# One even order of two-tile steps for TensorE, ScalarE and VectorE, and one threshold for two tiles, in thresholded attention followed by two feed-forward blocks

### What is the reference?

```python
def _attn_ref(q, k, v, tau):            # q, k, v: (4, 8, 576, 64), f32
    scale = 1.0 / np.sqrt(q.shape[-1])
    scores = scale * np.matmul(q, k.transpose(0, 1, 3, 2))
    thresh = np.max(scores, axis=-1, keepdims=True) - tau
    scores = np.where(scores >= thresh, scores, -1000000000.0)
    scores = scores - np.max(scores, axis=-1, keepdims=True)
    attn = np.exp(scores)
    attn = attn / (np.sum(attn, axis=-1, keepdims=True) + 1e-09)
    return np.matmul(attn, v)
# then, on the 2304 x 512 result:
#   h = x @ w_in (512 x 2048); g = h * tanh(softplus(h)); x = g @ w_out
#   out = ((x @ w_a) * (x @ w_b)) @ w_out2     (512 x 1536 and back)
```

### Which lines change?

TensorE's list for two pairs is put into one repeating order: the scores of a tile, transpositions, the scores of the next tile, values, transpositions. ScalarE's list is put into the matching order: two exponentials in a row, then evacuations and splits. VectorE computes the thresholds of two tiles in one instruction, after both row maxima, and the mask waits for one count per two tiles. The reciprocals move: the early ones of an even pair stand behind the two masks of their step, the late ones of an even pair stand behind the masks of the step before the one in which they stood; the other two stay where they were. No arithmetic changes. The second halves of the two lists, for the odd pair, are changed in the same way and left out here.

```diff
@@ -280,46 +280,46 @@
                 transpose(m - 1, 0)
                 score(m, 3)
                 values(m - 2, 1)
+                values(m - 2, 2)
                 transpose(m - 1, 1)
                 score(m, 4)
+                transpose(m - 1, 2)
                 score(m, 5)
-                values(m - 2, 2)
-                transpose(m - 1, 2)
+                values(m - 2, 3)
+                transpose(m - 1, 3)
+                transpose(m - 1, 4)
                 score(m, 6)
-                transpose(m - 1, 3)
+                transpose(m - 1, 5)
                 score(m, 7)
-                values(m - 2, 3)
-                transpose(m - 1, 4)
-                transpose(m - 1, 5)
+                values(m - 2, 4)
+                transpose(m - 1, 6)
+                transpose(m - 1, 7)
                 score(m, 8)
-                transpose(m - 1, 6)
+                transpose(m - 1, 8)
                 score(m + 1, 0)
-                values(m - 2, 4)
-                transpose(m - 1, 7)
-                transpose(m - 1, 8)
+                values(m - 1, 0)
...
@@ -528,53 +528,53 @@
 
                 evacuate(m - 2, 9)
                 exp_tile(m, 0)
-                split_hi(m + 1, 0, 0)
                 exp_tile(m, 1)
                 evacuate(m - 2, 10)
-                split_hi(m + 1, 1, 0)
+                split_hi(m + 1, 0, 0)
+                evacuate(m - 1, 0)
                 exp_tile(m, 2)
-                evacuate(m - 1, 0)
                 exp_tile(m, 3)
                 evacuate(m - 1, 1)
+                split_hi(m + 1, 1, 0)
+                split_hi(m + 1, 0, 1)
+                evacuate(m - 1, 2)
                 exp_tile(m, 4)
-                split_hi(m + 1, 0, 1)
                 exp_tile(m, 5)
-                evacuate(m - 1, 2)
+                evacuate(m - 1, 3)
+                evacuate(m - 1, 4)
                 split_hi(m + 1, 1, 1)
+                evacuate(m - 1, 5)
                 exp_tile(m, 6)
-                evacuate(m - 1, 3)
                 exp_tile(m, 7)
-                evacuate(m - 1, 4)
-                evacuate(m - 1, 5)
-                exp_tile(m, 8)
                 evacuate(m - 1, 6)
-                exp_tile(m + 1, 0)
                 x_out(m - 2)
-                split_hi(m + 2, 0, 0)
                 evacuate(m - 1, 7)
                 evacuate(m - 1, 8)
+                exp_tile(m, 8)
+                exp_tile(m + 1, 0)
+                evacuate(m - 1, 9)
...
@@ -697,13 +697,12 @@
                 dve.tensor_reduce(nmax[:, n % 2:n % 2 + 1], S[n % 2][:, :, 0:HALF], AX.XY, ALU.max,
                                   negate=True).then_inc(s_max, 1)
 
-            def threshold(p, t):
+            def thresholds(p, t):
                 if p >= PAIRS:
                     return
                 n = TILES * p + t
-                dve.wait_ge(s_max, n + 1)
-                dve.tensor_scalar(thr[:, n % 2:n % 2 + 1], nmax[:, n % 2:n % 2 + 1], -1.0, tau_sb[:],
-                                  ALU.mult, ALU.subtract).then_inc(s_thr, 1)
+                dve.wait_ge(s_max, n + 2)
+                dve.tensor_scalar(thr[:], nmax[:], -1.0, tau_sb[:], ALU.mult, ALU.subtract).then_inc(s_thr, 1)
 
             def mask(p, t):
 
@@ -711,7 +710,7 @@
                     return
                 n = TILES * p + t
                 dve.wait_ge(s_exp, n + 1)
-                dve.wait_ge(s_thr, n + 1)
+                dve.wait_ge(s_thr, n // 2 + 1)
                 if p > 1 and t == 0:
                     dve.wait_ge(s_T, GROUPS * (p - 2) + 7)
                 elif p > 1 and t == 5:
@@ -730,19 +729,20 @@
                 part = slice(4, TILES) if late else slice(0, 4)
                 dve.reciprocal(rinv[:, p % 2, part], den[:, p % 2, part]).then_inc(s_rinv, 1)
 
-            def two_tiles(p, t, of=None, late=0):
+            def two_tiles(p, t, first=None, then=None, last=None):
 
                 a, b = (p, t), (p, t + 1) if t + 1 < TILES else (p + 1, 0)
                 row_max(*a)
-                threshold(*a)
-                if of is not None and late:
-                    inverse(of, late)
+                if first is not None:
+                    inverse(*first)
                 row_max(*b)
-                threshold(*b)
-                if of is not None and not late:
-                    inverse(of, late)
+                thresholds(*a)
+                if then is not None:
+                    inverse(*then)
                 mask(*a)
                 mask(*b)
+                if last is not None:
+                    inverse(*last)
 
             for i in range(2):
                 dve.memset(q_t[i][:, ZERO_A:BQ].bitcast(f32), 0.0).then_inc(s_zero, 1)
@@ -760,14 +760,14 @@
                               ALU.subtract).then_inc(s_loA, 1)
             dve.wait_ge(s_tau, 16)
             for m in range(0, PAIRS, 2):
-                two_tiles(m, 0, m - 1, 1)
+                two_tiles(m, 0, first=(m - 1, 1))
                 two_tiles(m, 2)
-                two_tiles(m, 4, m, 0)
+                two_tiles(m, 4, last=(m, 0))
                 two_tiles(m, 6)
-                two_tiles(m, 8)
-                two_tiles(m + 1, 1, m, 1)
+                two_tiles(m, 8, last=(m, 1))
+                two_tiles(m + 1, 1)
                 two_tiles(m + 1, 3)
-                two_tiles(m + 1, 5, m + 1, 0)
+                two_tiles(m + 1, 5, then=(m + 1, 0))
                 two_tiles(m + 1, 7)
             inverse(PAIRS - 1, 1)
```

More of the change, by code:

```diff
@@ L282, in two_pairs @@
                 values(m - 2, 1)
+                values(m - 2, 2)
                 transpose(m - 1, 1)
                 score(m, 4)
+                transpose(m - 1, 2)
                 score(m, 5)
-                values(m - 2, 2)
-                transpose(m - 1, 2)
+                values(m - 2, 3)
+                transpose(m - 1, 3)
+                transpose(m - 1, 4)
                 score(m, 6)
-                transpose(m - 1, 3)
+                transpose(m - 1, 5)
                 score(m, 7)
-                values(m - 2, 3)
-                transpose(m - 1, 4)
-                transpose(m - 1, 5)
+                values(m - 2, 4)
+                transpose(m - 1, 6)
+                transpose(m - 1, 7)
                 score(m, 8)
-                transpose(m - 1, 6)
+                transpose(m - 1, 8)
                 score(m + 1, 0)
-                values(m - 2, 4)
-                transpose(m - 1, 7)
-                transpose(m - 1, 8)
+                values(m - 1, 0)
+                transpose(m - 1, 9)
+                transpose(m - 1, 10)
                 score(m + 1, 1)
-                transpose(m - 1, 9)
+                transpose(m, 0)
                 score(m + 1, 2)
-                values(m - 1, 0)
-                transpose(m - 1, 10)
+                values(m - 1, 1)
+                transpose(m, 1)
                 score(m + 1, 3)
-                transpose(m, 0)
+                transpose(m, 2)
                 score(m + 1, 4)
-                values(m - 1, 1)
+                values(m - 1, 2)
+                transpose(m, 3)
                 score(m + 1, 5)
-                transpose(m, 1)
+                transpose(m, 4)
                 score(m + 1, 6)
[L312 to L316, removed]
+                values(m - 1, 3)
                 transpose(m, 5)
                 transpose(m, 6)
+                score(m + 1, 7)
+                transpose(m, 7)
                 score(m + 1, 8)
-                values(m - 1, 3)
                 values(m - 1, 4)
-                transpose(m, 7)
                 transpose(m, 8)
@@ L552, in two_pairs @@
                 x_out(m - 2)
-                split_hi(m + 2, 0, 0)
                 evacuate(m - 1, 7)
                 evacuate(m - 1, 8)
+                exp_tile(m, 8)
+                exp_tile(m + 1, 0)
+                evacuate(m - 1, 9)
+                evacuate(m - 1, 10)
+                split_hi(m + 2, 0, 0)
+                evacuate(m, 0)
                 exp_tile(m + 1, 1)
+                exp_tile(m + 1, 2)
+                evacuate(m, 1)
                 split_hi(m + 2, 1, 0)
-                evacuate(m - 1, 9)
@@ L559, in two_pairs @@
-                exp_tile(m + 1, 2)
-                evacuate(m - 1, 10)
+                evacuate(m, 2)
                 exp_tile(m + 1, 3)
-                evacuate(m, 0)
                 exp_tile(m + 1, 4)
+                evacuate(m, 3)
                 split_hi(m + 2, 0, 1)
-                evacuate(m, 1)
+                split_hi(m + 2, 1, 1)
+                evacuate(m, 4)
                 exp_tile(m + 1, 5)
-                split_hi(m + 2, 1, 1)
-                evacuate(m, 2)
                 exp_tile(m + 1, 6)
-                evacuate(m, 3)
@@ L571, in two_pairs @@
-                evacuate(m, 4)
                 evacuate(m, 5)
+                evacuate(m, 6)
+                evacuate(m, 7)
                 exp_tile(m + 1, 7)
-                evacuate(m, 6)
                 exp_tile(m + 1, 8)
```

(1 more changed line is left out.)

### Where does the old version spend its time?

One profiled execution on the slowest core, in us unless ns is written; L12 is line 12 of the kernel. 1 busy time (PEld: TensorE's weight loads), 2 busy tenths in 40 slices (PEclk: granted clock), 3 DMA queues, 4 the chain that ended last, 5 costly groups with the idle time before them and its releaser, 6 DMA issues.

```text
span 1223.6 us, 18558 instructions
## 1 busy us (share of the span) xinstructions
PE 1144.9 (94%) x6648; PEld 1033.6 (84%) x6648; DVE 717.4 (59%) x1447; ACT 556.5 (45%) x1083; POOL 336.6 (28%) x370
## 2 busy tenths in 40 slices
PE   4799999999878899999999998999999999999998
PEld 3566666666667799999999998999999999999997
DVE  5788887888479987878878799232121121221211
ACT  3677777777645554445454455432112121121211
POOL 4778888887346300000000023640000000000000
PEclk9999999999989999999999999999999999999999
DMA  5323424320223200000000012320000000000000
GB/s 137 78 63 87 98 53 99 83 67 23 89 69 88 77 1 1 0 0 0 0 0 0 0 38 59 112 70 27 1 1 26 0 26 0 0 26 0 26 1 26
DMA packets 32043, 47.44 MB, mean 39 GB/s; under 512 B 5872, under 2 KB 15088, under 8 KB 31984
## 3 DMA queue, kind: packets, MB, share of 16 engines
q1 hardware_dynamic: 31504, 46.09, 14.8%
q10 hardware_dynamic: 480, 0.59, 0.2%
HBM read 41.94 MB, written 4.72 MB: 38 GB/s over the span
## 4 chain that ended last, share of the span: by engine, by line
PE 73%; DVE 15%; issue 6%; ACT 4%; DMA 1%; POOL 1%; SPq 1%; DVEq 0%; ACTq 0%; POOLq 0%
PE AB L331 4%; PE OB L399 4%; PE BB L333 4%; PE OB L398 4%; PE AB L333 4%; PE AB L332 4%; PE BB L332 4%; PE BB L331 4%; PE OB L397 4%; PE HB L332 4%; PE YB L331 4%; PE HB L331 4%; PE HB L333 4%; PE YB L333 4%; PE YB L332 4%
## 5 line engine op out<-in xcount | busy, mean ns | idle before, releaser
L906 POOL TENSOR_TENSOR W<-stage,W 128x512 fp32r<-128x512 f32 x63 | 92.5, 1485 | 405.8 <-ACT W L465 405.8
L849 DVE TENSOR_TENSOR bc<-AB,bc 128x384 f32<-128x384 f32 x72 | 40.1, 558 | 264.6 <-ACT bc L663 264.6
L663 ACT ACTIVATE bc<-BB 128x384 f32<-128x384 f32 x72 | 35.3, 490 | 262.7 <-PE BB L333 259.8
L331 PE MATMUL HB<-x_hi,W 128*128 128x384 f32 x384 | 131.9, 343 | 16.5 <-POOL W L906 16.5
L331 PE MATMUL YB<-g_hi,W 128*128 128x384 f32 x384 | 130.1, 339 | 6.1 <-DVE g_lo L775 6.0
L477 ACT ACTIVATE e_sb<-S,nmax 128x576 f32<-128x576 f32 x144 | 106.9, 742 | 57.0 <-DVE nmax L697 56.9
L697 DVE TENSOR_REDUCE nmax<-S 128x1 f32<-128x576 f32 x144 | 108.7, 755 | 39.1 <-PE S L229 23.6
L332 PE MATMUL HB<-x_lo,W 128*128 128x384 f32 x384 | 130.4, 340 | 0.0
L333 PE MATMUL HB<-x_hi,W 128*128 128x384 f32 x384 | 130.1, 339 | 0.0
L333 PE MATMUL YB<-g_hi,W 128*128 128x384 f32 x384 | 129.9, 338 | 0.0
L332 PE MATMUL YB<-g_lo,W 128*128 128x384 f32 x384 | 129.6, 337 | 0.0
(11 more groups left out here) (86 smaller groups left out, 2686.4 us busy)
## 6 DMA issues: line engine op xcount, KB each, us to landing
stage<-w SPq DMA_DIRECT2D x68, 256.0 KB, 2.7
qk_raw<-qkT SPq DMA_DIRECT2D x32, 288.0 KB, 4.3
v_sb<-v SPq DMA_DIRECT2D x16, 320.0 KB, 3.2
out<-xT SPq DMA_DIRECT2D x18, 256.0 KB, 2.6
qk_raw<-qkT SPq DMA_DIRECT2D x30, 144.0 KB, 3.8
qk_raw<-qkT SPq DMA_DIRECT2D x30, 128.0 KB, 4.2
qk_raw<-qkT SPq DMA_DIRECT2D x30, 16.0 KB, 3.9
qk_raw<-qkT ACTq DMA_DIRECT2D x2, 144.0 KB, 5.8
```

The source lines that it names most:

```text
L331: pe.matmul(o, w_hi, m_hi, start=first, stop=False)
L906: pool.tensor_tensor(w_slot(q, 1), stage[stage_of[q]][:], w_slot(q, 0).bitcast(f32), ALU.subtract).then_inc(s_wlo, 1)
```

### How fast was the old version?

| what | before |
|---|---|
| time, median of 3 runs | 1225.48 us (1223.79 to 1226.29) |
| the profiled execution | 1225.6 us, span 1223.6 us |
| PE busy | 1144.9 us (94%) |
| DVE busy | 717.4 us (59%) |
| ACT busy | 556.5 us (45%) |
| POOL busy | 336.6 us (28%) |
| granted TensorE clock, mean | 0.994 |

### What did the forecast say?

It took the ring of scores, maximum, exponential and mask through two score buffers, mostly carried by VectorE, to set the attention's pace. Threshold and order gave 13 + 10 = 23 us off: 1202 us, 80% range 1186 to 1222.

### Faster or slower?

The edit cost 0.67% of the run time.

| what | before | after |
|---|---|---|
| time, median | 1224.73 us (1223.79 to 1226.29) | 1233.17 us (1232.76 to 1233.45) |
| ratio, 95% interval | 1 | 1.0067 (1.005 to 1.0085) |
| profiled execution, span | 1223.6 us | 1230.9 us |
| PE / DVE / ACT / POOL busy, us | 1144.9 / 717.4 / 556.5 / 336.6 | 1141.3 / 725.9 / 562.2 / 337.9 |
| granted clock, mean | 0.994 | 0.996 |

What follows compares the result with a forecast made beforehand.

Steps and rivals of the forecast that it cites:

- the first term: Steady attention, VectorE: dropping one 0.21 us threshold between the two maxima in each of 72 steps saves 15 us at most, say 13.
- The second term: Attention: the even order takes away part of the waits, such as ScalarE's 37.8 us for maxima; put at 10 us.
- cap of 26 us: Attention: TensorE's idle 4.4 us in 50, 0.36 us a step over 72 steps, limits threshold and order together.
- The strongest way to slower: Attention: moved reciprocals delay GpSimd and VectorE, 25 us come back against 13 saved, about 1237 us; slower had chance 0.14.

### Why was the prediction wrong?

The prediction was 1202 us, with 13 us gained by dropping one threshold in each of 72 steps and 10 us by the even order. The kernel took 1233.17 us against 1224.73.

**The main cause is the joint threshold,** one instruction that computes the thresholds of two tiles behind both row maxima. Put alone into the kernel before, it took the time from 1225.16 to 1249.85 us; taken alone out of the changed kernel, it brought the time from 1233.17 to 1226.01 us. The step that failed is the first term: "removes one threshold of 0.21 us from each of 72 steps; it stands between the two maxima ... 15 us at most, say 13". It read VectorE's busy time as its path. Three points went wrong:

1. The removed threshold was mostly not on the path. The second maximum of a step waits for its scores, and the threshold stood in that wait: with the order kept and only the threshold between them gone, the second maximum starts as long after the first as with it in six of the nine steps of two pairs, and 0.25 us earlier in two. By these steps some 8 x 2 x 0.25 = 4 us were there to gain (an estimate), not 15. The threshold fills that time, so it does not show as idle in the trace of before. The chain that ended last shows it. From 60 to 300 us, where the thresholds kept VectorE busy for 24.8 us, they hold 1.9% of the chain, 4.6 us; and VectorE, which the prediction had carry most of the pace, holds 20% by its lines below, against 46.5% for TensorE's:

```profile
by line: issue 15.5%; DVE nmax L697 14.1%; PE PT L252 12.2%; PE XO L268 11.3%; PE S L228 9.5%; PE S L229 6.5%; ACT e_sb L477 6.0%; ACT pT L509 4.8%; DVE prob L719 3.9%; PE S L221 3.6%; PE S L222 3.4%; DVE thr L705 1.9%; ACT xT L517 1.8%; PE
```

2. The remaining threshold moved onto the path. Before, the first mask waited for a threshold that had long been done, and started 0.19 us after the second maximum; now it waits for one that is computed in that very place. With only this wait changed in the kernel before, the interval became 0.36 us and the time 1232.52 us: 7.4 us.
3. The joint instruction is not 0.21 us long. It takes 228 to 1335 ns, mean 464 over the run, since it does not end before the GpSimd instruction that runs beside it; the 44 of 72 that took over 0.3 us show that, to within 0.04 us. In the kernel before with the joint threshold that is the other 17.3 of 24.7 us; in the new order the two costs were not parted. The Trainium skill describes such a block: by its page "SBUF — State Buffer", section "SBUF: two separate sides", VectorE in a mode that uses two ports and GpSimd lock a shared pair of ports, and "the other fully blocks". The Trainium skill's page "VectorE: DVE Perf Modes", section "What auto-detection actually checks", gives the condition for that mode, a single source and the destination in SBUF with outermost sizes above one that are both even or equal, which two columns meet. The traces agree: one column 212 to 217 ns, never held up, two columns held until GpSimd ends. No run kept the two columns and took the mode away, so that this mode is the reason follows from the page and is not shown here.

**The second term had about the right size, and the change spent it itself.** The even order was put at 10 us, a figure that was chosen under a cap of 26 us and not worked out, so that it came so close is partly luck. With single thresholds, with the reciprocals in their former places, and with ScalarE's split of the next pair's k close to its former place, the new order took 1215.80 us, 9.3 us less than the kernel before. ScalarE's wait for maxima, from which the gain was to come, fell from 37.8 to 16.5 us between 60 and 300 us. The change also moved the reciprocals (1222.40 us with them moved) and the k split (1226.01 us with that late too). So the sum runs: -9.3 for the order, +6.6 for the reciprocals, +3.6 for the split, +7.2 for the joint threshold, +8.1 together, against 8.4 measured; the terms are differences from one kernel to the next, so that they close is no proof of its own. The two middle steps are small beside the spread of their runs (up to 7 us), and their sum of 10.2 us is surer than either: by the rounds of two pairs at full granted clock (37.8 us with both moved, 36.7 with the split early, 36.3 with the reciprocals back too) the split is the larger, about 9 us of 12 in eight rounds (an estimate).

**The strongest way to slower was half right.** It had GpSimd wait longer for reciprocals and VectorE wait for GpSimd's sums. The second came: 9.2 us between 60 and 300 us in the changed kernel and 23.2 with single thresholds, none in the kernel before. The first did not: GpSimd's waits for reciprocals fell from 27.7 to 18.4 us in the changed kernel, and it waited 25.4 us for the k split instead, which was not foreseen. The prediction gave this way 25 us, of which 1.5 us in each of eight pairs had no row behind it, and the move of the reciprocals cost 6.6 by the medians, less by the rounds at full clock. It did not name the threshold, which it counted as a gain of 13 us.

**The costs do not add freely.** The joint threshold cost 24.7 us in the old order and 7.2 us in the new one. In the new order with the late split GpSimd had become the longest way: over 40% of the chain that ended last between 100 and 300 us lies on it with the joint threshold and also with single ones, where the kernel before shows none. A slower VectorE then partly fills time that would be spent waiting for GpSimd, as its wait for GpSimd's sums shows, 9.2 us with the joint threshold and 23.2 with single ones. That this is the whole difference is a reading of the traces and was not tested. In the same way the early split gave only 2.2 us while the joint threshold was there: GpSimd's 25.4 us of waiting for it became waiting for reciprocals.

### What carries over to other kernels?

Joining two small instructions saves only what they cost on the path: look first at their share of the chain that ended last, when the input of the instruction behind them arrives, and whether their reader now waits for a fresh result. Before making a one-column VectorE instruction wider, look at what GpSimd runs beside it. When an order is changed, keep the small producers (splits, reciprocals) that other engines wait for in their places, and move them by themselves: here their moves cost 10.2 us, all that the order had given.

### What did the runs show of the hardware?

A VectorE instruction on two f32 columns in SBUF took 228 ns at least and 1335 ns at most; each one of over 300 ns ended 0.01 to 0.04 us after the GpSimd instruction that was already running. On one column it took 212 to 217 ns whatever GpSimd did. VectorE's maxima and masks, which read the scores from PSUM, kept their 0.76 and 0.8 us beside GpSimd.

The trace of before held a warning that VectorE can be held up so. In the feed-forward blocks a VectorE product that reads one SBUF tile for both of its tensor inputs (m_u, line 791) took 0.55 us in 72 of 96 cases, and 1.62 to 1.66 us in the 24 that began while a GpSimd subtraction was running:

```profile
L791 DVE SCALAR_TENSOR_TENSOR m_n<-m_u x48: 548/553/1657, 330.1 to 753.7; 128x384 f32<-128x384 f32 x48
L791 DVE SCALAR_TENSOR_TENSOR bc<-m_u x48: 545/553/1654, 345.8 to 758.1; 128x384 f32<-128x384 f32 x48
```
